# GpSimd enters its overflow loop without its own wait for the output writes

### What does this kernel compute?

```python
out = np.zeros((N, D), dtype=np.float32)       # N = 1536, D = 512
for e in range(E):                             # E = 8
    for k in range(2):
        mask = top2[:, k] == e
        ...
        h = np.maximum(x[mask] @ w1[e], 0.0)
        out[mask] += top2_w[mask, k, None] * (h @ w2[e])
```

### What was edited?

One wait of GpSimd is removed, the one on `y_scattered` between its last write and its overflow loop. SyncE's wait on the same semaphore (line 688) stays.

```diff
                     src = prev[0:n, EARLY_TILES * v + i, :] if v < 2 else y_sb[0:n, i, :]
                     scatter(src, put_at[v % 2][0:n, i:i + 1]).then_inc(y_scattered, 16)
 
-            pool.wait_ge(y_scattered, 16 * ETILES * NE)
-
             def overflow(j):
                 pool.wait_ge(ov_meta, j + 1)
                 pool.sem_inc(ov_turn, 1)
```

### Where does the old version spend its time?

How to read it: one execution, slowest core, us unless ns; L and a number is a source line. 1 busy time by engine, 2 the same in 40 slices (tenths; PEclk the granted TensorE clock), 3 DMA queues, 4 the chain that set the end, 5 groups by cost and what they waited for, 6 DMA issues and landing times.

```text
span 864.0 us, 14029 instructions
## 1 busy us (share of the span) xinstructions
PE 830.4 (96%) x4716; PEld 765.4 (89%) x4716; DVE 534.7 (62%) x1102; ACT 436.9 (51%) x838; POOL 286.6 (33%) x367
## 2 busy tenths in 40 slices
PE   3999999999999999999999998999999999999994
PEld 2999999999978888888888887989999999999982
DVE  3899999999975546544554774663646464555520
ACT  1889887988864545544454543342524343342310
POOL 3778788878530000000000033422041322314131
PEclk8999999999999999999999998999999999999998
DMA  8787788777546324333232246374574654646021
GB/s 213 187 228 217 205 227 236 211 210 177 169 128 213 104 97 147 122 96 96 77 98 73 98 162 220 119 250 124 173 230 134 214 160 147 198 133 200 20 72 28
DMA packets 60432, 134.21 MB, mean 155 GB/s; under 512 B 9380, under 2 KB 12708, under 8 KB 60372
## 3 DMA queue, kind: packets, MB, share of 16 engines
q1 hardware_dynamic: 51988, 113.77, 44.4%
q0 software_dynamic: 7568, 18.18, 6.3%
q10 hardware_dynamic: 816, 1.50, 0.8%
HBM read 80.91 MB, written 28.23 MB: 126 GB/s over the span
## 4 chain that ended last, share of the span: by engine, by line
PE 94%; DVE 2%; DMA 1%; ACTq 1%; issue 1%; ACT 0%; POOL 0%; SPq 0%; POOLq 0%; DVEq 0%
PE banks L1168 84%; PE banks L1216 7%; PE banks L1444 1%; PE banks L1424 1%; ACTq L936 1%; DMA k_lm<-bits 1%; DMA k_raw<-in_k_dram 0%; PE banks L1336 0%; DVE xT_l L1561 0%; DVE pT_l L1561 0%; DVE probs L1616 0%; PE banks L1385 0%; DVE o_sum L1853 0%; ACT xT_h L1103 0%; POOL out_dram L885 0%
## 5 line engine op out<-in xcount | busy, mean ns | idle before, releaser
L1168 PE MATMUL banks<-xT_h,experts 128*128 128x400 f32 (+2 forms) x576 | 153.1, 335 | 3.1 <-DVE xT_l L1561 3.1
L1168 PE MATMUL banks<-hT_h,experts 128*128 128x400 f32 (+1 forms) x448 | 116.1, 342 | 0.0
L1168 PEld LDWEIGHTS banks<-xT_h,experts 128*128 128x128 f32 x576 | 106.1, 192 | 4.1 <-DVE xT_l L1561 3.9
L1114 ACT ACTIVATE hT_h<-banks 128x400 fp32r<-128x400 f32 (+2 forms) x64 | 29.7, 465 | 149.8 <-PE banks L1168 149.6
L1616 DVE TENSOR_SCALAR_CACHE_REDUCE probs<-banks 128x768 f32<-128x768 f32 x96 | 91.9, 957 | 21.4 <-PE banks L1168 17.1
L855 POOL DMA_INDIRECT x_sorted<-x_all,sl_lo x12 | 14.1, 1177 | 264.8 <-issue 250.0
L965 ACT CAST pT_h<-banks 128x384 fp32r<-128x384 f32 x192 | 83.2, 485 | 35.0 <-PE banks L1216 34.7
L1561 DVE SCALAR_TENSOR_TENSOR pT_l<-banks,pT_h 128x384 fp32r<-128x384 f32 x192 | 97.1, 547 | 4.0 <-ACT pT_h L965 3.7
L956 ACT ACTIVATE probs<-probs,neg_max 128x768 f32<-128x768 f32 x96 | 91.1, 949 | 16.4 <-DVE probs L1616 15.4
L1168 PE MATMUL banks<-xT_l,experts 128*128 128x400 f32 (+2 forms) x288 | 96.6, 336 | 0.0
L1941 DVE SCALAR_TENSOR_TENSOR hT_l<-banks,hT_h 128x400 fp32r<-128x400 f32 (+2 forms) x64 | 33.5, 523 | 96.9 <-ACT hT_h L1114 96.9
(11 more groups left out here) (241 smaller groups left out, 1843.6 us busy)
## 6 DMA issues: line engine op xcount, KB each, us to landing
stage_all<-in_moe_w_dram SPq DMA_DIRECT2D x64, 512.0 KB, 4.3
wi_raw<-in_moe_w_in_dram SPq DMA_DIRECT2D x48, 256.0 KB, 2.9
wo_raw<-in_moe_w_out_dram SPq DMA_DIRECT2D x48, 256.0 KB, 2.7
x_sorted<-empty_row SPq DMA_DIRECT2D x7, 1548.0 KB, 6.7
xs<-x_sorted SPq DMA_DIRECT2D x14, 403.1 KB
k_hh<-k_pair_h SPq DMA_DIRECT2D x28, 192.0 KB
q_raw<-in_q_dram SPq DMA_DIRECT2D x8, 384.0 KB, 4.9
k_raw<-in_k_dram SPq DMA_DIRECT2D x8, 384.0 KB, 5.5
```

The costliest lines, as they stand in the source:

```text
L1114: nc.scalar.activation(hidden(n)[0], banks[:, n % 2, 0:width(n // ECH)], ACT.Relu).then_inc(h_high, 1)
L1168: ins = mm(o, lhsT, rhs, start=first and n == 0, stop=last and n == len(pairs) - 1)
```

### How long did it take before?

| what | value |
|---|---|
| median of 3 runs | 864.76 us (863.4 to 865.49) |
| the profiled execution's own time | 866.02 us |
| its span | 864.0 us |
| TensorE (PE) busy | 830.4 us, 96% |
| VectorE (DVE) busy | 534.7 us, 62% |
| ScalarE (ACT) busy | 436.9 us, 51% |
| GpSimd (POOL) busy | 286.6 us, 33% |
| packets of the queue of indirect DMAs (q0) | 7568, 18.18 MB |

### What was expected?

TensorE bounds the kernel until 851.7 us, then GpSimd's closing drain sets the end; starting it 2.5 us earlier takes 864.8 to 862.4 us. With no gain (864.6) and a larger gain (near 861) as alternatives, it predicted 862.6 us, between 860.7 and 865.1.

### Did it help?

New time over old: 0.997, so close to no change.

The changed kernel takes 862.5 us, the median of 12 runs (860.32 to 863.85), where the kernel before takes 865.0 us beside it (12 runs, 863.4 to 866.07). The ratio is 0.997, 95% interval 0.9961 to 0.9978: 2.5 us faster, clear of the noise and small. The profiled execution took 862.35 us, its span is 860.4 us.

A forecast was written before the change was run, and what follows sets the result against it.

The forecast's parts named there:

- The end is GpSimd's, SyncE has slack: Closing of the block: GpSimd's 6.93 us drain sets the end; SyncE has 6.9 us to spare, its wait costs nothing.
- The wait held the drain back by 2.5 us, from 854.4 to 856.9: GpSimd's tail: the removed wait delayed the closing drain from the last issue's end at 854.4 to 856.9, 2.5 us.
- The drain is work of about 6.9 us that doesn't depend on the landing: GpSimd's closing drain: fixed length, running from 854.4 to 861.3 while the write lands; 862.4 us, chance one half.
- neither other branch: Closing drain: 6.9 us only after landing, 864.6 us, three tenths; or starting during the last issue, near 861, two tenths.
- fixed length: GpSimd's closing drain taken as 6.93 us of work whatever came before; chance one half.
- The path to a slower kernel: Closing drain polls or cleans up more with descriptors in flight, 9 to 10 us from the landing: 867 us.
- The likeliest branch: Closing drain of fixed length starts at 854.4: gain 2.4 us (0.28%), time 862.4 us, chance one half.
- The three branches: Closing drain: fixed length 862.4 us, one half; no gain 864.6 us, three tenths; larger gain near 861, two tenths.
- within 0.3%: Whole kernel: time within 0.3% of before, chance 0.60; faster by over 0.3% had 0.34, slower 0.06.

### Why was the prediction right?

**The main cause.** The kernel ends with a drain on GpSimd's queue at the close of the block. It took 6.9 us, and the removed wait was all that kept it from starting 2.5 us earlier. With the wait the landing of the last write (2.3 us) and the drain's work (6.9 us) added up; without it they overlap. From the end of the last scaling to the end of the kernel 11.5 us became 9.0 us, and the medians went from 865.0 to 862.5 us. Put back behind the overflow loop but ahead of the drain, the wait gave 865.3 us again. With no closing drain the kernel had the same tail with the wait (4.7 and 4.8 us in two profiled runs) as without it (4.7 us).

**The end is GpSimd's, SyncE has slack: right.** The prediction said that the wait left on SyncE costs nothing, as SyncE's own drain takes 13 ns and the engine then idles for 7.0 us. After the change SyncE still stood ready 4.6 us before the end (drain at 855.8, closing semaphore at 860.4). SyncE's wait sets the end only where GpSimd's drain is gone or short; the tail is then 4.7 us.

**The wait held the drain back by 2.5 us, from 854.4 to 856.9: right.** Measured 2.5 us.

**The drain is work of about 6.9 us that doesn't depend on the landing: right for this kernel, too simple as a rule.** The prediction gave this mechanism a chance of one half, against three tenths for a drain that spends its 6.9 us only after the landing and two tenths for one that starts during the last issue. It ran 6.94 us from the end of the issue, and 6.94 us from the end of a 3.5 us fill set behind the issue. So neither other branch happened: the sequencer does take up the drain while the issue runs (its row reads 7.99 us), but that gains nothing.

What the prediction called a fixed length follows the number of indirect DMAs. This came out when an additional drain was set ahead of the last four writes (856.9 us), or after 32 of the 84 DMAs (860.0 us). With 84 indirect DMAs (24 writes of sorted rows, 28 reads, 32 writes) since the launch it was 6.94 us, with 80 it was 6.65, with 52 since the last drain 4.4, and with four 0.4 behind a fill. That is near 0.08 us for each: (6.94 - 0.4) / 80. A drain also waits until those DMAs have landed. With only four to account for it ended 0.1 us behind SyncE's wait for the last write, and behind four reads, the last of which landed 9.5 us after its issue had ended, it ended 10.9 us after that issue. So its end is close to the later of two: the landing, or the end of GpSimd's last instruction and 0.08 us for each indirect DMA since the drain before. This holds within 0.3 us in all of these cases but the last, where the drain ended 1.4 us behind the landing. In the kernel before, the wait made the second start after the first.

The Trainium skill, "VectorE: DVE Perf Modes", section "The DRAIN you can't avoid", tells of a boilerplate DRAIN of about 12 ns, constant and on all five engines. If the closing drains are of that kind, the trace of the kernel before agrees for SyncE (13 ns) and VectorE (17 ns), and differs for ScalarE (67 ns), TensorE (3031 ns, ending with its last matmul at 851.7) and GpSimd behind indirect DMAs (6932 ns). The measurement decides.

**The path to a slower kernel did not occur.** It had the drain poll or clean up longer with descriptors in flight. The drain had the same 6.9 us with the write in flight as after its landing.

**The size: right.** The likeliest branch was put at 862.4 us, the forecast at 862.6, and 862.5 us was measured. The three branches with their chances make a mean of 862.8 us, so the forecast stood between the two. The gain of the likeliest branch, 2.4 us, was measured as 2.5. The gain was 0.29% by medians, at the very bound between "within 0.3%" and faster, as was said.

**What is noise.** The two profiled spans differ by 3.6 us, 1.1 more than the medians. TensorE ended at 851.7 and 850.6 us, by the share of time near 535 us in which its clock was granted at 1.2 GHz. The kernel with the wait put back behind the loop had it end at 851.9, and one and the same program, the kernel before without its closing drain, had it end at 852.3 and at 850.3 in two profiled runs. The part behind the last scaling, 2.5 us, is what the runs let us put down to the change.

What stays open is what the drain does in its 0.08 us per DMA, whether it counts DMAs or their packets or rows (all writes and reads here are of 96 to 128 rows, so these go together), what the 1.4 us behind a late landing are, and why this work isn't done while GpSimd idles between issues.

### What carries over to other kernels?

Look at the last instruction of each engine's sequencer before the end, not only at busy time: the 6.9 us of drain stood in no busy share, and the chain of waits stopped short of it. Here a wait ahead of an end-of-program step was paid in full, though that step didn't need it and another engine already waited for the same thing. GpSimd had issued 84 indirect DMAs here, and an additional drain in one of its gaps, before the last four, took over most of the closing one: 4.3 us of the tail, and 856.9 against 862.5 us by the medians. It has to stand where its wait for landings delays nothing. Leaving the closing drain out gave the same tail of 4.7 us; whether a program can do without that drain in general no run here shows.

### What did the runs show of the hardware?

- A GpSimd drain costs near 0.08 us for each indirect DMA since the previous drain (6.94 us for 84, 4.4 for 52, 0.4 for four), counted from the end of the last thing GpSimd ran. At 84 it was the same with all DMAs landed (6.93 us) and with one still in flight (6.94).
- It also waits for their landing: behind four reads in a stretch with DMA engines over 90% busy it ended at 608.5 us, 10.9 us behind the last issue and 1.4 us behind the last landing (607.1).
- GpSimd's drain row begins when its sequencer takes it up: the row of 7.99 us began at 852.19, and its first 1.05 us passed while the issue before it (852.25 to 853.24) was about to run and ran.
